# Splitting the second MLP's input weights during the first MLP, by way of DRAM

## The edit

A DRAM tensor `w2_dram` is added that holds the second MLP's `w_in` as 16 split pieces, low and high part. From pair 4 (`W2_FROM`) to pair 35, in every second pair one piece of `moe2_w_in` is loaded into the first half of `w_stage`; GpSimd splits it at the end of that pair, the high part going into the second half and the low part over the piece; at the end of the next pair SP stores both, 512 KB, to DRAM. In the last tile of the first MLP, where the pieces were loaded and split before, SP loads the two parts of each piece from DRAM to their places in `w_in_hi` and `w_in_lo`, after waiting on `hidden_ready` for the `up` that reads them last; GpSimd has no `split_in` there. TensorE waits for these loads (`w2_in_place`) instead of `w_in_ready` in the first tile of the second MLP.

```diff
+    w2_dram = nc.dram_tensor("w2_dram", (FC, P, 2, KC, P), F32, kind="Internal").ap()
...
+        W2_FROM = 4
...
             def load_w_in(m):
-                src, f = (w1_in, m) if m < FC else (w2_in, m - FC)
                 if m >= 2:
                     sp.wait_ge(w_in_ready, m - 1)
-                sp.dma_start(w_stage[:, m % 2], src[:, P * f:P * f + P].rearrange("(c p) n -> p c n", p=P)).then_inc(w_in_loaded[m % 2], 16)
+                sp.dma_start(w_stage[:, m % 2], w1_in[:, P * m:P * m + P].rearrange("(c p) n -> p c n", p=P)).then_inc(w_in_loaded[m % 2], 16)
+
+            def load_w2(n):
+                if n == 0:
+                    sp.wait_ge(w_in_ready, FC)
+                else:
+                    sp.wait_ge(w2_stored, 16 * n)
+                sp.dma_start(w_stage[:, 0], w2_in[:, P * n:P * n + P].rearrange("(c p) n -> p c n", p=P)).then_inc(w2_loaded, 16)
+
+            def store_w2(n):
+                sp.wait_ge(w2_split, n + 1)
+                sp.dma_start(w2_dram[n], w_stage[:]).then_inc(w2_stored, 16)
+
+            def place_w2(n):
+                sp.wait_ge(hidden_ready, STEPS - FC + n + 1)
+                if n == 0:
+                    sp.wait_ge(w2_stored, 16 * FC)
+                if n >= 4:
+                    sp.wait_ge(w2_in_place[n % 4], 32 * (n // 4))
+                for part, to in enumerate((w_in_hi, w_in_lo)):
+                    sp.dma_start(to[:, :, P * n:P * n + P].bitcast(F32), w2_dram[n, :, 1 - part]).then_inc(w2_in_place[n % 4], 16)
...
                 for n in (F + 1, F + 2):
                     if STEPS - FC <= n < STEPS:
-                        load_w_in(FC + n - (STEPS - FC))
+                        place_w2(n - (STEPS - FC))
+                if W2_FROM <= p < W2_FROM + 2 * FC:
+                    n, late = divmod(p - W2_FROM, 2)
+                    if late:
+                        store_w2(n)
+                    else:
+                        load_w2(n)
...
+            def split_w2(n):
+                piece, hi = w_stage[:, 0], w_stage[:, 1].bitcast(F32R)
+                pool.wait_ge(w2_loaded, 16 * (n + 1))
+                pool.tensor_scalar(hi, piece, 1.0, 1.0, ALU.mult, ALU.mult).then_inc(w2_hi_ready, 1)
+                pool.wait_ge(w2_hi_ready, n + 1)
+                pool.tensor_tensor(piece.bitcast(F32R), piece, hi.bitcast(F32), ALU.subtract).then_inc(w2_split, 1)
...
-                for n in (F + 1, F + 2):
-                    if STEPS - FC <= n < STEPS:
-                        split_in(FC + n - (STEPS - FC))
                 if F + 3 < STEPS_ALL:
                     split_out(F + 3)
                 if window and G < GROUPS:
                     normalise(G)
+                if W2_FROM <= p < W2_FROM + 2 * FC and (p - W2_FROM) % 2 == 0:
+                    split_w2((p - W2_FROM) // 2)
...
                 if i == TILES:
-                    pe.wait_ge(w_in_ready, FC + f + 1)
+                    pe.wait_ge(w2_in_place[f % 4], 32 * (f // 4 + 1))
```

More of the change, by code:

```diff
@@ L189, in build @@
         w_in_ready = sem("w_in_ready")
+        w2_loaded = sem("w2_loaded")
+        w2_hi_ready = sem("w2_hi_ready")
+        w2_split = sem("w2_split")
+        w2_stored = sem("w2_stored")
+        w2_in_place = [sem(f"w2_in_place{i}") for i in range(4)]
         w_out_loaded = [sem(f"w_out_loaded{i}") for i in range(2)]
@@ L417, in _ @@
                           allow_small_or_imprecise_dtypes=True).then_inc(iotas_set, 1)
+            def split_w2(n):
[4 more added lines that the diff above has]
+                pool.tensor_tensor(piece.bitcast(F32R), piece, hi.bitcast(F32), ALU.subtract).then_inc(w2_split, 1)
             def split_in(m):
-                f = m % FC
                 pool.wait_ge(w_in_loaded[m % 2], 16 * (m // 2 + 1))
-                if m >= FC:
-                    pool.wait_ge(hidden_ready, STEPS - FC + f + 1)
-                piece, hi, lo = w_stage[:, m % 2], w_in_hi[:, :, P * f:P * f + P], w_in_lo[:, :, P * f:P * f + P]
+                piece, hi, lo = w_stage[:, m % 2], w_in_hi[:, :, P * m:P * m + P], w_in_lo[:, :, P * m:P * m + P]
                 pool.tensor_scalar(hi, piece, 1.0, 1.0, ALU.mult, ALU.mult).then_inc(w_in_hi_ready, 1)
```

## The program it belongs to

```python
x = attention(q, k, v, n_global, n_local)     # 4 x 8 heads, 768 tokens, 96 local and 8 global keys
x = x.transpose(0, 2, 1, 3).reshape(3072, 512)
h = x @ moe_w_in;  x = (h * cos(h)) @ moe_w_out
h = maximum(x @ moe2_w_in, 0);  out = (h * h) @ moe2_w_out
```

## Where the time went without the edit

| | us |
|---|---|
| median of 3 runs | 1290.38 |
| the profiled execution, its own time | 1287.4 |
| its span, first to last instruction | 1285.6 |
| PE busy | 1244.2 (97%) |
| DVE busy | 712.4 (55%) |
| POOL busy | 622.6 (48%) |
| ACT busy | 562.8 (44%) |
| DMA queue of SP | 100.77 MB, 27.7% of 16 engines |

### Its profile

The page is one execution under the profiler, slowest core; times in us unless marked ns, Lnnn a source line. Parts: engine busy times, 40 slices in busy tenths (PEclk is TensorE's granted clock), DMA queues, the critical chain, the costliest instruction groups (busy, mean ns, idle before and its releaser), DMA issues.

```text
span 1285.6 us, 18074 instructions
## 1 busy us (share of the span) xinstructions
PE 1244.2 (97%) x6240; PEld 991.5 (77%) x6240; DVE 712.4 (55%) x1434; ACT 562.8 (44%) x1164; POOL 622.6 (48%) x687
## 2 busy tenths in 40 slices
PE   5689999999999999999998899999999999999998
PEld 4567777777777777777776778888888888888887
DVE  6568777777767777676789962223222323222222
ACT  4655666666666666666432322222222222222221
POOL 4767455544555544555477753333333333333332
PEclk9999999999999999999999999999999999999999
DMA  4633223323222322231142332131131131321211
GB/s 122 168 87 91 74 65 101 78 64 92 80 69 77 98 73 65 69 101 49 42 143 79 97 101 67 44 114 49 49 115 47 44 115 50 93 71 44 80 49 58
DMA packets 131748, 102.01 MB, mean 79 GB/s; under 512 B 62912, under 2 KB 97856, under 8 KB 131648
## 3 DMA queue, kind: packets, MB, share of 16 engines
q1 hardware_dynamic: 131648, 100.77, 27.7%
HBM read 88.15 MB, written 12.58 MB: 78 GB/s over the span
## 4 chain that ended last, share of the span: by engine, by line
PE 89%; DVE 7%; ACT 2%; POOL 1%; issue 1%; DMA 0%; SPq 0%; DVEq 0%; ACTq 0%; POOLq 0%
PE psum L519 13%; PE psum L521 13%; PE psum L520 13%; PE psum L545 7%; PE psum L543 7%; PE psum L544 7%; PE psum L538 7%; PE psum L540 6%; PE psum L539 6%; PE psum L574 3%; PE psum L610 3%; PE psum L595 2%; PE psum L555 2%; DVE act_a L959 1%; DVE act_a L967 1%
## 5 line engine op out<-in xcount | busy, mean ns | idle before, releaser
L434 POOL TENSOR_SCALAR w_out_hi<-w_out_raw 128x512 fp32r<-128x512 f32 x192 | 141.3, 736 | 605.8 <-PE psum L545 320.3
L519 PE MATMUL psum<-x_parts,w_in_hi 128*128 128x512 f32 x768 | 310.5, 404 | 0.0
L521 PE MATMUL psum<-x_parts,w_in_lo 128*128 128x512 f32 x768 | 304.0, 396 | 0.0
L520 PE MATMUL psum<-x_parts,w_in_hi 128*128 128x512 f32 x768 | 303.2, 395 | 0.0
L436 POOL TENSOR_TENSOR w_out_lo<-w_out_raw,w_out_hi 128x512 fp32r<-128x512 f32 x192 | 263.0, 1370 | 16.0
L975 DVE TENSOR_TENSOR g_lo<-act_a,g_hi 128x512 fp32r<-128x512 f32 x192 | 149.2, 780 | 184.1 <-ACT g_hi L771 180.9
L761 ACT ACTIVATE hs<-psum 128x512 f32<-128x512 f32 x96 | 57.3, 597 | 364.4 <-PE psum L521 364.4
L519 PEld LDWEIGHTS psum<-x_parts,w_in_hi 128*128 128x128 f32 x768 | 144.4, 188 | 37.0 <-issue 6.5
L521 PEld LDWEIGHTS psum<-x_parts,w_in_lo 128*128 128x128 f32 x768 | 144.2, 188 | 34.3
L520 PEld LDWEIGHTS psum<-x_parts,w_in_hi 128*128 128x128 f32 x768 | 144.6, 188 | 31.7
L538 PE MATMUL psum<-g_hi,w_out_hi 128*128 128x512 f32 x384 | 158.7, 413 | 10.0 <-DVE g_lo L975 10.0
(11 more groups left out here) (74 smaller groups left out, 1641.6 us busy)
## 6 DMA issues: line engine op xcount, KB each, us to landing
w_out_raw<-in_moe_w_out_dram SPq DMA_DIRECT2D x192, 256.0 KB, 2.7
vals<-in_v_dram SPq DMA_DIRECT2D x80, 112.0 KB
w_stage<-in_moe_w_in_dram SPq DMA_DIRECT2D x32, 256.0 KB, 3.1
raw<-in_k_dram SPq DMA_DIRECT2D x96, 64.0 KB, 2.4
raw<-in_q_dram SPq DMA_DIRECT2D x96, 64.0 KB, 2.2
y_dram<-y_stage SPq DMA_DIRECT2D x24, 256.0 KB, 3.6
x_raw<-y_dram SPq DMA_DIRECT2D x6, 1024.0 KB, 5.3
out_dram<-y_stage SPq DMA_DIRECT2D x24, 256.0 KB, 3.4
```

The source lines that it names most:

```text
L434: pool.tensor_scalar(hi, row, 1.0, 1.0, ALU.mult, ALU.mult).then_inc(w_out_hi_ready, 1)
L519: pe.matmul(to, hi, x[:, 0, c], start=(c == 0), stop=False)
L520: pe.matmul(to, hi, x[:, 1, c], start=False, stop=False)
L521: last = pe.matmul(to, lo, x[:, 0, c], start=False, stop=(c == KC - 1))
```

## On the chip

Run time went down by 1.1%.

The changed kernel takes 1275.8 us (median of 4 runs, 1274.5 to 1276.2) against 1290.23 us before: ratio 0.9886, 95% interval 0.9869 to 0.9903. In a later run side by side it was 1275.59 against 1290.25 us. The profiled execution took 1276.14 us (span 1274.3). The prediction was 1277.9 us in 1275.5 to 1282.5: the right way and the right place, with a time 2.1 us too long.

What follows compares the result with a forecast made beforehand. TensorE was taken as the bound, losing 12.8 us to VectorE in the first MLP's last tile: 1287.4 - 12.8 + 0.3 + 0 + 0 = 1274.9 us, plus 3.0 us carried over: 1277.9 us, range 1275.5 to 1282.5.

Steps and rivals of the forecast that it cites:

- What bounds the kernel: First MLP's last tile: TensorE loses 12.8 us because VectorE, slowed by GpSimd's w_in splits, is late with g_lo.
- VectorE fits into the pair without the splits: Last tile: without w_in splits VectorE needs 9.4 or 9.9 us a pair, under TensorE's 11.06; 12.5 us net regained.
- The 8.50 us: Last tile: VectorE's busy time in one pair without w_in splits, taken as base for the other pairs.
- the count under full contention (10.7): Last tile: two VectorE operations pass per split, the others take 0.6 us each; fullest pair 10.7 us, under 11.06.
- The 0.3 us kept back for a short wait: Last tile: taken off the 12.8 us regained for a short wait somewhere, leaving 12.5 us.
- The first rival: Last tile: VectorE stays the bound under strict blocking, 11.7 us in four pairs, 2.6 us lost, 1280.5 us; chance 0.11.
- The attention stage: Every second pair from 4: added load and split lie in idle time; an angle stretched by 2.1 us; cost 0.
- The slack: Attention chain: four idle times of 0.82, 0.4, 0.48 and 0.83 us, 2.5 us together, to cover the 2.1 us stretch.
- the second rival: Attention stage, odd pairs from 5: contention moves onto the path, TensorE waits 1.7 us each, 1305 us; chance 0.07.
- SP and the transfers: Store issues 0 to 0.5 us each, off the path; the last tile's 32 loads delay no needed w_out load; cost 0.
- The third rival: Last tile: transfers delay w_out loads, about 1 us in 8 pairs or more, 1286 to 1292 us; chance 0.05.
- carry over: Whole kernel: the timed median's 3.0 us above the profiled execution was added to 1274.9 us, giving 1277.9 us.

Runs made afterwards that it cites:

- splits_back: The changed kernel with 16 idle splits on GpSimd put back in the first MLP's last tile, nobody waiting for them: 1291.02 us.
- stress1: The changed kernel with one more idle split in each of pairs 4 to 35: 1275.30 us.
- splits_half: The changed kernel with 8 idle splits put back in the first MLP's last tile, one a pair: 1279.02 us.
- stress2: The changed kernel with two more idle splits in each of pairs 4 to 35: 1276.18 us.
- dropped: The kernel before without the 16 loads and splits of the second MLP's w_in, nothing in their place (output wrong): 1276.03 us.
- before_again: The kernel before, unchanged, run again: 1290.25 us, 10 executions from 1287.4 to 1291.4.

## Review

### Why the prediction was right, point by point

**What bounds the kernel.** Right. The 12.8 us of the earlier trace rows came back as 12.85, and `splits_back` shows the cause: GpSimd's instructions slowing VectorE, with nothing waiting for them.

**VectorE fits into the pair without the splits.** Right, but with less room than I gave it: I said 9.4 us for a pair with `low_raw`, 9.9 for the one with output copies, 10.7 at most. Windows after, each as long as a pair, answer to the earlier trace rows (all engines; VectorE has the third busy time). The first has the output copies, the second neither these nor a `low_raw`, the third a `low_raw`:

```profile
651.00:662.05 11.05, 11.05 (x50) 9.00 (x49) 8.26 (x13) 4.62 (x8) 5.36 (x5) 1.00 0.30 94
...
673.15:684.20 11.05, 11.05 (x49) 9.01 (x49) 10.09 (x13) 3.66 (x6) 4.46 (x5) 1.00 0.78 249
...
706.30:717.35 11.05, 11.05 (x49) 9.01 (x49) 10.33 (x14) 4.29 (x7) 5.01 (x5) 1.00 0.48 143
```

Over the seven such windows between 651.00 and 728.40 us VectorE is busy 8.26 to 10.60 us, 9.8 on average. The 8.50 us of the earlier trace rows, taken as the base of all pairs, was too short a base: a window with nothing added has 10.09 us, because its two `gate`s take 2.85 us together (from 677.21) where an undisturbed one takes 0.68. So 9.4 was up to 0.9 us too low, and the count under full contention (10.7) was the better guide. The 0.3 us kept back for a short wait were not needed. The first rival, strict blocking with 11.7 us a pair, did not come true: no pair exceeded 11.06. The Trainium skill's note in "Advanced Engine Details and Errata", VectorE Performance Modes, that GpSimd's instructions and VectorE's in its two-port mode block each other, agrees with the runs in that the two slow each other; the runs add that what TensorE pays depends on the room around them, from 0 for 32 more splits (`stress1`) to 9.7 us for eight (`splits_half` to `splits_back`).

**The attention stage.** Cost 0, as said, but one step of the description was misread. I had `load_w2` behind the pair's last `w_out` load and expected GpSimd to wait 0.5 us for it. In the code it stands ahead of both `w_out` loads; the first was issued at 143.8 us and its split began at 154.4. No wait for it is seen. The split follows `normalise` at once:

```profile
385.49 3.22 POOL L485 TENSOR_SCALAR probs<-probs,row_inv 128x232 f32<-128x232 f32 x4
388.68 1.04 POOL L454 TENSOR_SCALAR w_stage<-w_stage 128x512 fp32r<-128x512 f32 x1
389.81 1.27 POOL L456 TENSOR_TENSOR w_stage<-w_stage 128x512 fp32r<-128x512 f32 x1
391.06 0.62 POOL L470 TENSOR_SCALAR w_out_hi<-w_out_raw 128x512 fp32r<-128x512 f32 x1
```

and the `angle` beside the `split_out` behind it stretched by 1.0 us (3.35 us, 391.48 to 394.83, against 2.3) instead of 2.1:

```profile
391.48 0.48 DVE L990 TENSOR_SCALAR turns<-hs 128x512 f32<-128x512 f32 x1
391.99 1.39 DVE L992 TENSOR_SCALAR turns<-turns 128x512 f32<-128x512 f32 x1
```

The slack was therefore more than enough, and the second rival far off, as `stress1` and `stress2` show. That it is 2.5 us was never measured: it is a sum of four idle times.

**SP and the transfers.** Right: no cost, and `w_out` loads not even slower (2.7 us before and after). 32 loads and 16 stores cost nothing that `dropped` could gain back. The third rival falls.

**The size.** Here one term was mis-sized. The sum was made against the profiled execution, and I let the 3.0 us between it and the timed median "carry over" to the changed kernel. They did not in full: the time measured is 0.9 us above the 1274.9 us of the sum without that term. `before_again` shows that executions of the kernel before differ by whether one or both of the 3.1 us waits are followed by a stretch at the lower clock; the second one cost 2.6 us there. Those stretches belong to the waits and went with them. With 15.45 us for an execution that has both, 1290.3 becomes 1274.8; with 12.85, 1277.4; the measured 1275.8 lies between. I had seen one such stretch in the earlier trace rows and used it only to lower the range's end by 2 us; it belonged in the sum. How often each wait draws such a stretch was not counted, since only the profiled executions show it. What varies in pair 0, behind the wait of 5.4 us, stays in both kernels: from the copy of chunk 3 to that of chunk 4 the profiled executions of all these kernels took either 11.4 to 11.7 us or 12.6 to 12.9.

### What to carry to other kernels

An engine off the critical path can set the time through another engine's instruction lengths: when one operation takes 0.69 us here and 1.66 us there, look for what the neighbour runs at that moment. Move such work to a stage whose binding engine isn't the slowed one, and count the room there in the neighbour's idle time; half as much work in the tight stage cost a quarter of the loss. And where a profiled execution is faster than the timed median of the same kernel, ask first whether the stall to be removed is what varies.

### What the runs showed of the hardware that was not expected

- Waits of TensorE of the same length (3.12 to 3.16 us) were followed by the lower clock in one execution and not in the next; where it came, matmuls stood 0.43 us apart for 3 us (701.85 to 704.84 in the profile before) or 5 us (742.41 to 747.53 in `before_again`).
- GpSimd's one-input instruction of a `w_in` split took 0.61 us at its shortest and 1.06 us at its longest, the two-input one 1.26 and 1.78 us; four one-input instructions a pair added 9.5 us to VectorE's busy time in 120 us, and cost TensorE 2.25 us.
- With GpSimd busy 71 and VectorE 72 of 80 us, TensorE still lost only 1.35 us in 36 pairs.
- Storing 8.4 MB to DRAM in a stage where DMA was busy for 0.34 of the time, and loading them back in one where it was then busy for 0.48, cost no time against `dropped`, which does neither.
